# The first heads' copies moved to ScalarE, the clears to GpSimd, and the first weights' loads spread behind later heads

## The chip, the cores and the metric

One core of a Trainium2 chip (trn2) runs the whole program in one launch. The metric is device time in microseconds (us) of one execution; lower is better. The engines are named as in the profile: PE is TensorE's matmul, PEld its weight load, DVE is VectorE, ACT is ScalarE, POOL is GpSimd, SP is SyncE, which here only issues DMAs. Each engine works through its own list in order and is held by semaphores.

## What is computed

Block-causal attention over 32 (batch, head) pairs of 576 x 64, a top-2 mixture of 8 experts over 2304 tokens, and a dense two-layer block with the gate h * relu6(h + 3) / 6:

```python
def _attn_ref(q, k, v):                     # (4, 8, 576, 64)
    scores = scale * np.matmul(q, k.transpose(0, 1, 3, 2))
    mask = block_i >= block_j               # blocks of 64 positions
    scores = np.where(mask, scores, -1000000000.0)
    scores = scores - np.max(scores, axis=-1, keepdims=True)
    attn = np.exp(scores)
    attn = attn / (np.sum(attn, axis=-1, keepdims=True) + 1e-09)
    return np.matmul(attn, v)

def _moe_ref(x, w_gate, w_noise, noise, w1, w2):
    noisy_logits = x @ w_gate + np.log1p(np.exp(x @ w_noise)) * noise
    ... # two best experts of each token, softmax of their two logits
    h = np.maximum(x[mask] @ w1[e], 0.0)
    out[mask] += top2_w[mask, k, None] * (h @ w2[e])

def _moe2_ref(x, w_in, w_out):
    h = x @ w_in
    return (h * np.clip(h + 3.0, 0.0, 6.0) / 6.0) @ w_out
```

## The kernel before

The program has three stages: attention over 32 heads, the experts' tiles of 640 tokens, and the dense block in tiles of 384 tokens. The change touches only the start of the attention stage and the loads that run beside its first ten heads.

**A head on the engines.** PE computes scores twice for each head h. First come the *maxima* (`maxima(h, tiles)`, L1257): five products of the masked q and k at high precision part alone, in the order of query tiles 4, 3, 2, 0, 1. Each lands in a PSUM bank that DVE reads with a row maximum (`row_max`, L899, into `negmax`); PE may write tile 3 only after the maximum of tile 4, and so on, since two banks are shared by the five. Then `max_row(h)` (L1300, with the identity `ident_r`) turns the maxima into a row, ACT copies that row into `q_aux` (L716, L717), and the *scores* (`scores(h, parts)`, L1320 and L1321) are computed with keys on partitions, with the row as one more contraction. ACT takes their exponentials into `ex` (L726), and PE multiplies these with `v_aug` (`outputs`, L1337). `v_aug` holds v, a column of ones, and the products v times gates, which PE makes for a pair of heads at a time (`v_gates(pair)`, ten passes of L1269 out of `v_tr` and `gates`) and DVE copies into `v_aug` (L906). In PE's loop an iteration h holds the maxima of head h+2, the scores of head h+1 and the outputs of head h, woven together.

**What a head needs.** q and k are split in a high and a low part. ACT writes the high parts (`high_q`, L705, into `q_aux`; `high_k`, L710, into `k_hl`). POOL subtracts to get the low parts (`low_parts`, L597 and L604). A copy of k's high part in `k_aux` and of q's in `q_lh` is made by DMA for heads 2 and later (`copy_parts`, L415 and L416), and for heads 0 and 1 (`EARLY = 2`) by DVE from the raw q and k (`high_copies`, L856). The mask is 33 rows that POOL makes in two buffers of `stage` (four `affine_select`, L559 to L566, after DVE's clears L859 to L861); DVE copies them into the rings of heads 0 and 1 (`mask_rows`, L849), and SP sends them by DMA to heads 2 and 3 (L446). The padded columns of the buffers are cleared once, by DVE in `other_pads` (L872 to L885), which also places the gates (L891). It stands between the fourth and the fifth row maximum of head 0.

**Loads.** SP's list sets their order: heads 0 and 1, the gates, `v_tr` of pair 0, q and k of pair 1, v of pair 0, the mask rows, `v_tr` and v of pair 1, then four weight units of 512 KB each (L435, into `stage`, whose first two buffers hold the mask until it has been sent), and then the loop over heads from 2, in which head h's copies wait for ACT. In the loop an even head is followed by the next pair's q, k and `v_tr`, and from head 6 on by the v of pair h/2 - 1. POOL splits weight unit u into high and low parts (`split`) after the low parts of head 6 + 3u.

Of the kernel before, what the change touches and what calls it, by code (L numbers as in the profile page):

```python
# [5 lines left out]
P = 128  # L6
# [9 lines left out]
def build_attention_moe(nc, q_t, k_t, v, v_t, w_gates, noise, w1, w2, w_in, w_out, out):  # L16
# [69 lines left out]
    with ExitStack() as ctx:  # L86
# [136 lines left out]
        pads_ready = sem("pads_ready")  # L223
        gates_zeroed = sem("gates_zeroed")
# [6 lines left out]
        rows_zeroed = sem("rows_zeroed")  # L231
# [97 lines left out]
        SEND_AT = STEP_AT[0][8] + 5  # L329

# [41 lines left out]
        def _(sp):  # L372
# [78 lines left out]
            for u in range(STG):  # L451
                load_w((u, u, True), w_src(0, u))
# [89 lines left out]
        def _(pool):  # L542
# [8 lines left out]
            def then(ins):  # L551
# [58 lines left out]
            g.memset(ones[:], 1.0).then_inc(const_step, 1)  # L610
            steps[0] += 1
            pool.wait_ge(const_step, steps[0])
# [82 lines left out]
        def _(act):  # L695
# [40 lines left out]

            for h in range(3):
                high_q(h)
                high_k(h)
                if h == 0:  # L740
# [101 lines left out]
        def _(dve):  # L842
# [8 lines left out]
            def high_copies(h):  # L851


                wait_loaded(dve, h)
                for dst, src in ((k_aux[0:DH, h, 0:S], k_raw[0][0:DH, h, :]), (q_lh[DH:P, h, 0:S], q_raw[0][:, h, :])):
# [662 lines left out]
```

## Time and profile before

| | us |
|---|---|
| median of 3 runs | 1203.87 (1202.26 to 1205.24) |
| the profiled execution | 1199.28 |
| its span, first to last instruction | 1197.6 |
| PE busy in it | 1131.0 (94%) |
| DVE, ACT, POOL busy | 495.8, 406.1, 251.0 |

The profile is of one execution. The span is from its first to its last instruction; the rest, 1.7 us, lies around it. PE is the busiest engine, and its idle time is what can be gained without making it compute less. The durations of PE's rows overlap, since matmuls are pipelined; the chain of waits shows them laid end to end. The time of the profiled execution lies 4.6 us below the median of the three others, so a difference is worked out within the profile and then taken from the median.

### The profile page before, as it was taken

What the parts mean: (1) busy time and instruction counts of PE and PEld (TensorE: products, weight loads), DVE (VectorE), ACT (ScalarE), POOL (GpSimd) and SP (SyncE); (2) the same over time, 40 slices, a digit from 0 to 9 for tenths busy, and PEclk for the clock granted to TensorE, in tenths of its full rate; (3) what the DMA queues carried; (4) which work ended last, traced back from release to release, by engine and by line L of the source; (5) the groups of instructions that cost most, each with busy time, mean ns of one, the idle gap of its engine ahead of it and who ended that gap; (6) DMA issues with size and microseconds to landing.
All of it is one profiled execution on the core that took longest, in us unless ns stands there. A gap on an engine that the chain in (4) does not pass through costs nothing.

```text
span 1197.6 us, 18143 instructions
## 1 busy us (share of the span) xinstructions
PE 1131.0 (94%) x6622; PEld 1033.9 (86%) x6623; DVE 495.8 (41%) x1024; ACT 406.1 (34%) x759; POOL 251.0 (21%) x319
## 2 busy tenths in 40 slices
PE   3999999968999999999999999399999999999998
PEld 2999999957989898989898888289999999999997
DVE  6455556664242424343434343444333333333322
ACT  2555555412232323232323232333222222222222
POOL 6656566663010101010101010311010100100000
PEclk9999999987999999999999999689999999999999
DMA  9687777415343434343434353511011101100000
GB/s 234 143 193 186 187 173 166 110 24 194 121 154 128 145 131 145 126 153 118 158 114 158 114 158 114 204 50 30 33 36 44 33 21 44 35 26 0 27 1 27
DMA packets 84693, 127.45 MB, mean 106 GB/s; under 512 B 31452, under 2 KB 40924, under 8 KB 84640
## 3 DMA queue, kind: packets, MB, share of 16 engines
q1 hardware_dynamic: 71824, 95.01, 27.8%
q0 software_dynamic: 7440, 21.25, 6.2%
q10 hardware_dynamic: 5376, 10.49, 2.3%
q8 instruction: 32, 0.52, 0.2%
q14 instruction: 21, 0.17, 0.0%
HBM read 86.99 MB, written 30.54 MB: 98 GB/s over the span
## 4 chain that ended last, share of the span: by engine, by line
PE 93%; DVE 3%; DMA 1%; ACT 1%; issue 1%; POOL 1%; ACTq 0%; DVEq 0%; POOLq 0%
PE bank L1226 24%; PE bank L1225 24%; PE bank L1224 24%; PE bank L1337 9%; PE bank L1257 3%; PE bank L1321 2%; PE bank L1320 2%; PE bank L1269 2%; PE bank L1384 1%; PE bank L1300 1%; PE bank L1441 1%; DMA gb<-y_slots,route_tok 1%; DVE xtl L1120 1%; ACT xth L759 0%; PE bank L1288 0%
## 5 line engine op out<-in xcount | busy, mean ns | idle before, releaser
L1195 DVE SCALAR_TENSOR_TENSOR gg<-tt,bank 128x384 f32<-128x384 f32 x96 | 53.2, 554 | 208.1 <-ACT tt L822 208.1
L1337 PE MATMUL bank<-v_aug,ex 128*128 128x128 f32 x960 | 129.3, 277 | 0.0
L822 ACT ACTIVATE tt<-bank 128x384 f32<-128x384 f32 x96 | 47.2, 492 | 236.0 <-PE bank L1226 236.0
L1337 PEld LDWEIGHTS bank<-v_aug,ex 128*128 128x128 f32 x960 | 121.9, 192 | 2.4
L899 DVE TENSOR_REDUCE negmax<-bank 128x1 fp32r<-128x576 f32 (+4 forms) x160 | 83.7, 541 | 90.9 <-PE bank L1257 88.4
L726 ACT ACTIVATE ex<-bank 128x448 f32<-128x448 f32 (+2 forms) x128 | 61.0, 503 | 82.2 <-PE bank L1321 82.2
L1139 DVE SCALAR_TENSOR_TENSOR ht0l<-bank,ht0h 128x320 fp32r<-128x320 f32 x64 | 30.8, 491 | 140.0 <-ACT ht0h L775 140.0
L1224 PE MATMUL bank<-xth,wa 128*128 128x320 f32 x256 | 80.5, 314 | 1.5 <-DVE xtl L1120 1.5
L685 POOL DMA_INDIRECT ga<-y_slots,route_tok x18 | 17.9, 996 | 297.1 <-DVE x L1171 237.7
L1225 PE MATMUL bank<-xtl,wa 128*128 128x320 f32 x256 | 80.1, 313 | 0.0
L1226 PE MATMUL bank<-xth,wa 128*128 128x320 f32 x256 | 80.0, 313 | 0.0
L672 POOL COPY idx<-idx_all 128x5 int32 x8 | 1.5, 188 | 372.6 <-issue 372.6
L775 ACT ACTIVATE ht0h<-bank 128x320 fp32r<-128x320 f32 x64 | 27.3, 438 | 152.9 <-PE bank L1226 144.4
L1224 PE MATMUL bank<-xth,wb 128*128 128x320 f32 x256 | 79.0, 309 | 0.0
L1225 PE MATMUL bank<-xtl,wb 128*128 128x320 f32 x256 | 79.0, 309 | 0.0
L1226 PE MATMUL bank<-xth,wb 128*128 128x320 f32 x256 | 79.0, 308 | 0.0
L1257 PE MATMUL bank<-k_aux,q_aux 96*128 96x288 f32 (+2 forms) x192 | 60.3, 370 | 17.0 <-DVE k_aux L856 9.4
L1139 DVE SCALAR_TENSOR_TENSOR ht1l<-bank,ht1h 128x320 fp32r<-128x320 f32 x64 | 31.4, 491 | 108.5 <-ACT ht1h L775 108.5
L775 ACT ACTIVATE ht1h<-bank 128x320 fp32r<-128x320 f32 x64 | 28.1, 439 | 135.0 <-PE bank L1226 134.6
L1224 PE MATMUL bank<-x2t0h,wa 128*128 128x384 f32 x192 | 66.8, 348 | 1.5 <-DVE x2t0l L1177 1.5
L1226 PE MATMUL bank<-x2t0h,wa 128*128 128x384 f32 x192 | 65.8, 343 | 0.0
L1225 PE MATMUL bank<-x2t0l,wa 128*128 128x384 f32 x192 | 65.6, 342 | 0.0
(211 smaller groups left out, 2950.6 us busy)
## 6 DMA issues: line engine op xcount, KB each, us to landing
stage<-in_moe_w SPq DMA_DIRECT2D x64, 512.0 KB, 3.6
y_slots<-zeros SPq DMA_DIRECT2D x40, 256.0 KB, 3.8
k_raw<-in_k_t SPq DMA_DIRECT2D x30, 288.0 KB, 5.2
y_slots<-ybuf ACTq DMA_DIRECT2D x8, 768.0 KB, 3.6
v_tr<-in_v_t SPq DMA_DIRECT2D x16, 288.0 KB, 5.1
out<-obuf SPq DMA_DIRECT2D x6, 768.0 KB, 3.2
q_raw<-in_q_t SPq DMA_DIRECT2D x15, 288.0 KB, 4.0
k_aux<-k_hl SPq DMA_DIRECT2D x30, 144.0 KB, 3.0
```

Source lines behind the costliest of these rows:

```text
L726: a.activation(ex[h % 2][:, lo:hi], st_view(h, n, lo, hi), ACT.Exp, scale=SCALE).then_inc(exp_done, 1)
L775: a.activation(ht[f % 2][0][:, i * HALF:(i + 1) * HALF], bank[:, 5 + (SUB + n) % 3, 0:HALF], ACT.Relu).then_inc(h_hi, 1)
L822: a.activation(tt[:], bank[:, 3 + f % 4, 0:T2], ACT.Relu, bias=0.5, scale=1.0 / 6.0).then_inc(relu_ready, 1)
L899: d.reduce_max(negmax[h % 2][:, at[0], at[1]:at[1] + 1], max_view(t), AX.X, negate=True).then_inc(max_done, 1)
L1139: d.scalar_tensor_tensor(out=at[1], in0=bank[:, 5 + (SUB + n) % 3, 0:HALF], scalar=0.0, in1=at[0].bitcast(F32), op0=ALU.max, op1=ALU.subtr ...
L1195: d.scalar_tensor_tensor(out=gg[f % 2][:], in0=tt[:], scalar=1.0, in1=bank[:, 3 + f % 4, 0:T2], op0=ALU.min, op1=ALU.mult).then_inc(g_read ...
L1224: t_.matmul(dst, ah, bh, start=start, stop=False)
L1225: t_.matmul(dst, ah, bl, start=False, stop=False)
L1226: return t_.matmul(dst, al, bh, start=False, stop=stop)
L1257: last = t_.matmul(view[:, c0:c1], q_aux[0:MROW, r, t * P:(t + 1) * P], k_aux[0:MROW, r, c0:c1], start=True, stop=True)
L1269: last = t_.matmul(flat[:, VG_AT + t * 2 * G2:VG_AT + t * 2 * G2 + WN], v_tr[pair % 2][:, t * P:(t + 1) * P], gates[:, pair % DC, :], star ...
L1337: last = t_.matmul(bank[:, O_BANK + i, t * ON:t * ON + WN], ex[h % 2][:, at:at + P], v_all[pair % 2][:, v_at:v_at + WN], start=c == 0, sto ...
```

## The change

Seven edits, all at the start of the attention stage:

1. **Early copies by ACT.** DVE's `high_copies` is gone. ACT makes the same four copies (`early_k`, `early_q`) between its own `high_q` and `high_k` of heads 0 and 1.
2. **Clears by POOL.** `ones`, the padded columns of `q_lh`, `k_hl`, `v_tr`, `ex` and `k_aux` are cleared by POOL at the front of its list, eight memsets ahead of the mask's `affine_select`s.
3. **Two semaphores for the mask sources**, so that POOL's first pair of `affine_select`s needs only the first source cleared.
4. **`other_pads` is taken apart.** DVE clears and fills `v_aug[i]` (`clear_v`) after the fifth maximum of head i, for i = 0 and 1; the gates are placed after head 0's.
5. **`v_gates(0)`** stands in PE's list inside head 1's maxima, ahead of tile 1, and no longer ahead of head 1; DVE's copy of it comes after head 1's maxima and `clear_v(1)`. Head 1's maxima no longer wait for it, head 2's do.
6. **Loads.** q and k of pair 1 go ahead of `v_tr` of pair 0; the mask rows go ahead of v of pair 0; v of pair 1 goes behind head 3's copies.
7. **The first four weight units** are loaded behind the copies of heads 5, 6, 7 and 9, one each, and not ahead of head 2's copies.

```diff
             load_qk(0)
             sp.dma_start(gate_raw[:], w_gates).then_inc(gate_loaded, 16)
+            load_qk(1)
             load_vt(0)
-            load_qk(1)
-            load_v(0)
             sp.wait_ge(rows_made, 2)
...
+            load_v(0)
             load_vt(1)
-            load_v(1)
-            sp.wait_ge(rows_sent, 32 * (RING - EARLY))
-            sp.wait_ge(rows_placed, 2 * EARLY)
-            for u in range(STG):
-                load_w((u, u, True), w_src(0, u))
...
+                if h == 3:
+                    load_v(1)
...
+                if h in FIRST_AT:
+                    if h == FIRST_AT[0]:
+                        sp.wait_ge(rows_sent, 32 * (RING - EARLY))
+                        sp.wait_ge(rows_placed, 2 * EARLY)
+                    u = FIRST_AT.index(h)
+                    load_w((u, u, True), w_src(0, u))
...
-            pool.wait_ge(rows_zeroed, 2)
+            g.memset(ones[:], 1.0).then_inc(ones_ready, 1)
+            g.memset(q_lh[:, :, S:SP_].bitcast(F32), 0.0)
+            g.memset(k_hl[:, :, S:SP_].bitcast(F32), 0.0)
+            for i in range(2):
+                g.memset(v_tr[i][:, S:SP_], 0.0)
+                g.memset(ex[i][:, EXC:EXW], 0.0)
+            g.memset(k_aux[0:DH, :, S:SP_].bitcast(F32), 0.0).then_inc(side_pads, 1)
+            pool.wait_ge(side_pads, 1)
             mq, mk = [x[0:32] for x in mask_src]
+            pool.wait_ge(rows_zeroed[0], 1)
...
+            pool.wait_ge(rows_zeroed[1], 1)
             pool.wait_ge(rows_made, 1)
...
             for h in range(3):
                 high_q(h)
+                if h < EARLY:
+                    early_k(h)
                 high_k(h)
+                if h < EARLY:
+                    early_q(h)
...
-                high_copies(h)
...
+            def clear_v(i):
+                d.memset(v_aug[i][BLK:P, :, FULL, :], 0.0)
+                d.memset(v_aug[i][0:BLK, :, FULL, DH:ON], 0.0)
+                d.memset(v_aug[i][:, :, 0:FULL, DH:ON], 0.0)
+                d.memset(v_all[i][:, 2 * NT * ON:], 0.0).then_inc(v_cleared, 1)
+                dve.wait_ge(v_cleared, i + 1)
+                d.memset(v_aug[i][:, :, 0:FULL, DH:DH + 1], 1.0)
+                d.memset(v_aug[i][0:BLK, :, FULL, DH:DH + 1], 1.0).then_inc(v_pads, 1)
+                dve.wait_ge(v_pads, i + 1)
...
+                row_max(h, 3, 1)
+                if h < EARLY:
+                    clear_v(h)
                 if h == 0:
-                    other_pads()
-                row_max(h, 3, 1)
-                if h % 2 == 0:
+                    place_gates()
+                if h == 1:
+                    v_gates(0)
+                elif h % 2 == 0 and h > 0:
                     v_gates(h // 2)
...
                 if more:
-                    if h % 2 == 0 and h >= 0:
+                    if h == -1:
+                        v_gates(0)
+                    elif h % 2 == 0 and h >= 0:
                         v_gates((h + 2) // 2)
...
                     maxima(h + 2, (1,))
-                    if h == -2:
-                        v_gates(0)
```

On PE, from the last maximum of head 0 to the first scores, before:

```order
L1257 MATMUL bank<-k_aux,q_aux 128x256 [waits max_done]
L1269 MATMUL bank<-gates,v_tr 128x128 [waits gate_placed,max_done,vt_loaded0]
L1269 MATMUL bank<-gates,v_tr 128x128 x4
L1257 MATMUL bank<-k_aux,q_aux 128x288 [waits max_done,early_high,vg_done,rows_placed,hi_done]
L1257 MATMUL bank<-k_aux,q_aux 128x288
L1300 MATMUL bank<-ident_r,negmax 98x128 [waits ident_ready,max_done]
L1300 MATMUL bank<-ident_r,negmax 98x128 x3
L1257 MATMUL bank<-k_aux,q_aux 128x512 [waits max_done]
L1320 MATMUL bank<-q_lh,k_hl 128x384 [waits early_high,pads_ready,row_placed,lo_done]
```

and with the change, up to head 1's last maximum and from there to head 2's first:

```order
L1281 MATMUL bank<-k_aux,q_aux 128x256 [waits max_done]
L1281 MATMUL bank<-k_aux,q_aux 128x288 [waits early_high,max_done,rows_placed,hi_done]
L1281 MATMUL bank<-k_aux,q_aux 128x288
L1325 MATMUL bank<-ident_r,negmax 98x128 [waits ident_ready,max_done]
...
L1345 MATMUL bank<-q_lh,k_hl 128x384 [waits early_high,side_pads,row_placed,lo_done]
...
L1294 MATMUL bank<-gates,v_tr 128x128 [waits gate_placed,side_pads,max_done,vt_loaded0]
L1294 MATMUL bank<-gates,v_tr 128x128 x4
L1281 MATMUL bank<-k_aux,q_aux 128x256 [waits max_done]
...
L1281 MATMUL bank<-k_aux,q_aux 128x288 [waits max_done,rows_sent,vg_done,copied2,hi_done]
```

The products of gates and v have moved from ahead of head 1's first maximum to behind head 0's second piece of scores. On DVE, from the mask rows to head 1's first maximum, before (a row `x4` is four maxima; the memsets of `v_aug` are those of `other_pads`):

```order
L849 TENSOR_TENSOR k_aux<-stage 33x640 [waits rows_made]
L856 TENSOR_TENSOR k_aux<-k_raw 64x576 [waits head_loaded1]
L856 TENSOR_TENSOR q_lh<-q_raw 64x576
L899 TENSOR_REDUCE negmax<-bank 128x1 [waits max_ready] x4
L872 MEMSET q_lh 128x4x64
L873 MEMSET k_hl 128x4x64
...
L891 COPY gates<-gate_raw 64x4x16 [waits gate_loaded,gates_zeroed,pads_ready]
L891 COPY gates<-gate_raw 64x4x16
L899 TENSOR_REDUCE negmax<-bank 128x1 [waits max_ready]
L906 COPY v_aug<-bank 128x5x2x16 [waits vg_ready]
```

and with the change:

```order
L878 TENSOR_TENSOR k_aux<-stage 33x640 [waits rows_made]
L918 TENSOR_REDUCE negmax<-bank 128x1 [waits max_ready] x5
L895 MEMSET v_aug 64x2x96
L896 MEMSET v_aug 64x2x32
L897 MEMSET v_aug 128x2x4x32
...
L910 COPY gates<-gate_raw 64x4x16 [waits gate_loaded,gates_zeroed,v_pads]
L910 COPY gates<-gate_raw 64x4x16
L918 TENSOR_REDUCE negmax<-bank 128x1 [waits max_ready] x5
L895 MEMSET v_aug 64x2x96
...
L925 COPY v_aug<-bank 128x5x2x16 [waits vg_ready,v_pads]
```

All five maxima of head 0 now stand together, with the clears behind them, and the copy L925 (L906 before) stands behind head 1's maxima. SP, behind the copies of heads 5 and 6, with the change (before, the same list has no `stage<-in_moe_w` row here; its first four stand ahead of head 2's copies):

```order
L421 DMA k_aux<-k_hl 64x576 [waits hi_done]
L422 DMA q_lh<-q_aux 64x576
L441 DMA stage<-in_moe_w 128x1024 [waits rows_placed,rows_sent]
L421 DMA k_aux<-k_hl 64x576 [waits hi_done]
L422 DMA q_lh<-q_aux 64x576
L396 DMA q_raw<-in_q_t 64x2x576 [waits early_high,lo_done]
L398 DMA k_raw<-in_k_t 64x2x576 x2
L403 DMA v_tr<-in_v_t 128x576 [waits vg_ready]
L410 DMA v_aug<-in_v 128x4x64 [waits pv_ready]
L410 DMA v_aug<-in_v 128x4x64
L413 DMA v_aug<-in_v 64x2x64
L441 DMA stage<-in_moe_w 128x1024
```

Two of the four moved units are seen: one between the copies of heads 5 and 6, one behind the v that head 6 brings.

## Rows read from the trace of the kernel before

**Rows 1.** The page, busy time of each engine and its share.
```profile
PE 1131.0 (94%) x6622; PEld 1033.9 (86%) x6623; DVE 495.8 (41%) x1024; ACT 406.1 (34%) x759; POOL 251.0 (21%) x319
```
**Rows 2.** Windows: stretch, length, busy of PE, PEld, DVE, ACT, POOL, granted clock, DMA share, GB/s.
```profile
16.00:22.00 6.00, 1.80 (x4) 1.12 (x4) 4.68 (x25) 0.00 (x0) 5.68 (x8) 1.00 1.03 307
40.00:46.00 6.00, 6.00 (x51) 5.92 (x50) 3.44 (x9) 3.52 (x9) 3.10 (x4) 1.00 0.69 158
```
**Rows 3.** The chain of waits, 0 to 80 us: start, length, what (xN: so many pieces).
```profile
1.04 0.59 DVE stage L859
...
7.60 0.82 DVE k_aux L849
...
10.03 1.30 DVE q_aux L849
...
15.22 0.77 DVE negmax L899
...
18.22 0.27 DVE q_lh L872
...
21.76 0.43 DVE negmax L899
22.28 2.49 PE bank L1269 x10
...
25.26 0.83 PE bank L1257 x2
...
33.01 0.76 PE bank L1337 x6
...
36.84 1.12 PE bank L1269 x10
```
**Rows 4.** Timeline of DVE: start, length, line, operation, names, shapes.
```profile
4.36 0.80 DVE L864 MEMSET negmax<- 128x392 f32 x2
...
19.19 0.22 DVE L877 MEMSET v_aug<- 64x192 f32 x1
...
21.13 0.59 DVE L891 COPY gates<-gate_raw 64x64 f32<-64x64 f32 x2
```
**Rows 5.** Timeline of POOL and ACT at the start; brackets: idle before, and its releaser.
```profile
4.03 0.71 POOL L559 TENSOR_SCALAR_AFFINE_SELECT stage<-stage 32x640 f32<-32x640 f32 x1 [3.48 <-DVE stage L861]
...
5.05 0.68 ACT L705 ACTIVATE q_aux<-q_raw 64x576 fp32r<-64x576 f32 x1 [2.93 <-DMA k_raw<-in_k_t]
...
8.64 0.53 POOL L573 MEMSET gates<- 128x512 f32 x1
...
9.25 2.73 POOL L597 TENSOR_TENSOR q_lh<-q_raw,q_aux 64x288 fp32r<-64x288 f32 x2
...
12.94 0.68 ACT L705 ACTIVATE q_aux<-q_raw 64x576 fp32r<-64x576 f32 x1 [2.87 <-DMA k_raw<-in_k_t]
...
34.72 1.55 POOL L597 TENSOR_TENSOR q_lh<-q_raw,q_aux 64x288 fp32r<-64x288 f32 x2
```
**Rows 6.** Timeline of PE: head 0's scores, head 1's last maximum, head 2's first.
```profile
27.64 0.66 PE L1320 MATMUL bank<-q_lh,k_hl 128*128 128x384 f32 x1
...
30.12 0.41 PE L1257 MATMUL bank<-k_aux,q_aux 96*128 96x256 f32 x1
...
31.66 0.74 PE L1257 MATMUL bank<-k_aux,q_aux 96*128 96x288 f32 x2
```
**Rows 7.** Timeline of PE: the first use of pair 3's v.
```profile
74.81 0.88 PE L1337 MATMUL bank<-v_aug,ex 128*128 128x128 f32 x6
```
**Rows 8.** Line L407, 67 to 68 us: pair 3's last v load, and its landing.
```profile
L407 SPq DMA_DIRECT2D v_aug<-in_v x1: 612/612/612, 67.5 to 67.5; - x1
...
DMA to landing us min/median/max: 6.9/6.9/6.9
```
**Rows 9.** Windows, a stretch ahead of that load.
```profile
61.00:64.00 3.00, 3.00 (x23) 2.92 (x23) 2.56 (x9) 2.05 (x5) 2.48 (x4) 1.00 0.15 32
```
**Rows 10.** DMA, 20 to 27 us, when the four weight units move.
```profile
DMA packets 788, 2.08 MB, mean 298 GB/s; under 512 B 106, under 2 KB 106, under 8 KB 788
```

More of the change, by code:

```diff
@@ L223, in build_attention_moe @@
         pads_ready = sem("pads_ready")
+        side_pads = sem("side_pads")
+        v_cleared = sem("v_cleared")
+        v_pads = sem("v_pads")
+        ones_ready = sem("ones_ready")
         gates_zeroed = sem("gates_zeroed")
@@ L230, in build_attention_moe @@
         rows_sent = sem("rows_sent")
-        rows_zeroed = sem("rows_zeroed")
+        rows_zeroed = [sem(f"rows_zeroed{n}") for n in range(2)]
         noise_loaded = [sem(f"noise_loaded{b}") for b in range(B)]
@@ L329, in build_attention_moe @@
         SEND_AT = STEP_AT[0][8] + 5
+        FIRST_AT = (5, 6, 7, 9)
         EXP_PARTS = [(0, 448), (448, 896), (896, 1408), (1408, 1600)]
@@ L609, in _ @@
                 low_parts(h)
-            g.memset(ones[:], 1.0).then_inc(const_step, 1)
-            steps[0] += 1
-            pool.wait_ge(const_step, steps[0])
+            pool.wait_ge(ones_ready, 1)
             then(g.affine_select(out=before[:], in_=ones[:], compare_op=ALU.is_gt, fill=0.0,
@@ L735, in softplus, with early_k, early_q @@
                 a.activation(sp_[1][:], sp_[0][:], ACT.Ln, bias=1.0).then_inc(sp_done, 1)
+            def early_k(h):
+                a.activation(k_aux[0:DH, h, 0:S], k_raw[0][0:DH, h, :], ACT.Copy).then_inc(early_high, 1)
+            def early_q(h):
+                a.activation(q_lh[DH:P, h, 0:S], q_raw[0][:, h, :], ACT.Copy).then_inc(early_high, 1)
             for h in range(3):
                 high_q(h)
+                if h < EARLY:
+                    early_k(h)
                 high_k(h)
+                if h < EARLY:
+                    early_q(h)
                 if h == 0:
@@ L849, in mask_rows @@
                     d.tensor_tensor(dst[AUX:MROW + 1, r, :], mask_src[n], mask_src[n], ALU.max).then_inc(rows_placed, 1)
-            def high_copies(h):
-                wait_loaded(dve, h)
-                for dst, src in ((k_aux[0:DH, h, 0:S], k_raw[0][0:DH, h, :]), (q_lh[DH:P, h, 0:S], q_raw[0][:, h, :])):
-                    d.tensor_tensor(dst, src, src, ALU.max).then_inc(early_high, 1)
             for n, (src, fill) in enumerate(zip(mask_src, ((1.0, 0.0, 0.0), (NEG, 1.0, 0.0)))):
@@ L860, in _ @@
                 d.memset(src[32:33, 0:S], fill[1])
-                d.memset(src[32:33, S:SP_], fill[2]).then_inc(rows_zeroed, 1)
+                d.memset(src[32:33, S:SP_], fill[2]).then_inc(rows_zeroed[n], 1)
             d.memset(q_aux[0:DH, :, S:SP_].bitcast(F32), 0.0)
@@ L865, in _, with place_gates @@
             dve.wait_ge(pads_ready, 2)
+            for n in range(2):
+                dve.wait_ge(rows_zeroed[n], 1)
             for h in range(EARLY):
                 mask_rows(h)
-                high_copies(h)
-            def other_pads():
-                d.memset(q_lh[:, :, S:SP_].bitcast(F32), 0.0)
-                d.memset(k_hl[:, :, S:SP_].bitcast(F32), 0.0)
-                d.memset(k_aux[0:DH, :, S:SP_].bitcast(F32), 0.0)
-                for i in range(2):
-                    d.memset(v_tr[i][:, S:SP_], 0.0)
-                    d.memset(v_aug[i][BLK:P, :, FULL, :], 0.0)
-                    d.memset(v_aug[i][0:BLK, :, FULL, DH:ON], 0.0)
-                    d.memset(v_aug[i][:, :, 0:FULL, DH:ON], 0.0)
-                    d.memset(v_all[i][:, 2 * NT * ON:], 0.0)
-                    d.memset(ex[i][:, EXC:EXW], 0.0).then_inc(pads_ready, 1)
-                dve.wait_ge(pads_ready, 4)
-                for i in range(2):
-                    d.memset(v_aug[i][:, :, 0:FULL, DH:DH + 1], 1.0)
-                    d.memset(v_aug[i][0:BLK, :, FULL, DH:DH + 1], 1.0).then_inc(pads_ready, 1)
-                dve.wait_ge(pads_ready, 6)
+            def clear_v(i):
[7 more added lines that the diff above has]
+                dve.wait_ge(v_pads, i + 1)
+            def place_gates():
                 dve.wait_ge(gates_zeroed, 1)
@@ L1264, in v_gates @@
                 pe.wait_ge(vt_loaded[pair % 2], 16 * (pair // 2) + 16)
-                pe.wait_ge(max_done, 10 * pair + (2 if pair else 5))
+                pe.wait_ge(max_done, 10 * pair + (2 if pair else 7))
                 if pair == 0:
                     pe.wait_ge(gate_placed, 2)
+                    pe.wait_ge(side_pads, 1)
                 for t in range(NT):
@@ L1330, in outputs @@
                         pe.wait_ge(v_loaded[pair % 2], 48 * (pair // 2) + 48)
+                        if h == 0:
+                            pe.wait_ge(v_pads, 2)
                         pe.wait_ge(vg_done, pair + 1)
```

3 lines of the change are left out of this document (2 added, 1 removed).

## The prediction

> **What bounds the kernel now.** I read the page first: PE is busy 94% of the span [rows 1], so what can be won is PE's idle time, less what the change gives back. Then the windows: PE is busy 1.80 of 6.00 us from 16 to 22 us, and all of it from 40 to 46 us [rows 2]. So the start is bound by something else, and the steady part of the attention stage by PE. The chain of waits says what binds the start [rows 3]. PE has its first product ready early, but DVE takes head 0's first maximum only at 15.22 us, since it first makes the mask rows and the copies of both heads (10.03 to 15.22 are head 1's four operations). After four maxima DVE clears pads (18.22 to 21.76), then takes the fifth. Then PE multiplies gates and v (2.49 us), and head 1 starts at 25.26. Head 0's scores start at 27.64 and head 2's first maximum at 31.66 [rows 6], with PE filled from there on. Whatever makes head 2 start earlier is won whole, if what comes later keeps up. I follow the time of head 2's first product.
>
> **PE's clock in these rows.** Ten passes of gates and v take 2.49 us at 22.28 and 1.12 us at 36.84; from 33.01 on six passes take 0.76, the fast pace [rows 3]. By durations this is 1.2 GHz until about 33.0 and 2.4 GHz after, though the clock column reads 1.00 in both stretches [rows 2]. PE had been nearly always busy since 22.28 when it rose.
>
> **The mask rows (clears by POOL, split semaphores).** POOL is idle 3.48 us before its first affine_select at 4.03 [rows 5]. The eight memsets now lie there. They clear 1152 columns in all; at the 0.53 us for 512 of the gates' memset [rows 5], and 0.07 each to start, that is 1.19 + 0.56 = 1.75 us, from about 0.9 (DVE's first clear is at 1.04 [rows 3]) to 2.65. The first source is cleared by then, so the four affine_selects start at 2.65 rather than 4.03. They took until 7.60, 3.57 us [rows 3, 5]; now 2.65 + 3.57 = 6.2. DVE is through with its own clears at 4.36 + 0.80 = 5.16 [rows 4] and makes q's mask rows until 5.2 + 1.3 = 6.5 (1.30 is the row while POOL works, 0.82 the one while it hardly does [rows 3]), then k's until 7.4. ACT has the data at 5.05 and takes 0.68 a copy [rows 5]; the second of its list, `early_k`, ends near 6.4. PE starts near 7.4, against about 9.4.
>
> **The removed copies.** Head 1's mask rows follow at once on DVE: 7.4 + 0.9 + 1.35 = 9.65. The maximum of head 0 then starts at 9.65, against 15.22. The four copies on ACT cost it 4 x 0.6 = 2.4 us of time in which it waits anyway: until 12.94 for pair 1's q and k [rows 5], which are now issued 0.4 us earlier.
>
> **The removed pads.** Four maxima took 15.22 to 18.22, and the fifth needs 0.43 [rows 3]. Undisturbed, all five end at 9.65 + 3.00 + 0.43 = 13.1, and head 1's first product goes at 13.1, since it waits no longer for gates and v. Before: 25.26. So far 12.2 us.
>
> **What is added behind.** DVE now clears v_aug of head 0: the stretch 19.19 to 21.13 covers both heads and the pads of v_tr and ex, half of it is 0.97 us; then it places the gates, 0.59 [rows 4], with waits 1.65 us, to 14.75. Head 1's first product was ready after 0.83 [rows 3], at 13.95, so its maximum is 0.8 late and with it the product of tile 3 and head 0's scores. These came 27.64 - 25.26 = 2.38 after head 1's start [rows 3, 6]; now 13.1 + 2.38 + 0.8 = 16.3, which is 11.3 earlier. The row of maxima needs ACT, which has pair 1's three copies to make first: 12.9 + 1.8 = 14.7, plus 0.8 for the row, 15.5, still inside. POOL's low parts of head 0 start near 8 and need 2.73 + 1.55 at most twice the quiet pace [rows 5], so end near 12.5, inside too.
>
> **Gates and v** now lie in PE's full stretch: 2.49 us at the slow pace, 1.12 at the fast [rows 3]. I take 2.5, as the clock should be low then. Head 1's last maximum product, at 30.12 before [rows 6], comes at 30.12 - 11.3 + 2.5 = 21.3. DVE takes that maximum until 22.2, clears the second v_aug until 23.1 and copies gates times v until 23.6 (the 0.49 between 24.77 and 25.26 [rows 3]). Head 2's first product waits for this copy, and PE would reach it at 31.66 - 11.3 + 2.5 = 22.85 [rows 6]. That is a stall of 0.8. Head 2 starts at 23.65 instead of 31.66: **8.0 us earlier**.
>
> **The clock.** PE is slow for 1.3 us after head 2's start before (31.66 to 33.01). With the same amount of work done slowly it rises at 25 us, and nothing changes. I count 0.
>
> **A rule of the skill on shared access.** DVE's mask copy reads two operands in SBUF and took 1.30 beside POOL's subtraction, 0.82 without [rows 3]; POOL's two took 2.73 against 1.55 [rows 5]. The Trainium skill, "SBUF — State Buffer", section "Who interferes with whom", says that a DVE instruction with two SBUF inputs contends with a GpSimd instruction that reads SBUF, not with one that only writes, and that the one that is later waits for the whole of the other. The trace agrees that they disturb each other. By the rule k's mask rows of head 1 could wait for a whole POOL subtraction and end 0.3 later, so the gain would be 7.7 instead of 8.0; POOL's memsets beside DVE's clears would cost nothing.
>
> **The moved loads.** Ahead of head 2's copies they only free the queue: the copies are used only at 31.66 [rows 6]. Where they go to, they compete. Two units now lie between 55 and 64 us (behind head 6 and head 7), ahead of pair 4's v_tr and pair 3's v. A DMA pause of 0.85 x 3 = 2.55 us lies there [rows 9]. At 298 GB/s [rows 10] a unit of 524 KB takes 1.76 us, two 3.5, so 1.0 is left over; at 158 / 0.69 = 229 GB/s [rows 2] a unit takes 2.29, and 2.0 is left over. Pair 3's v lands at 67.5 + 6.9 = 74.4 [rows 8] and is used at 74.81 [rows 7], 0.4 to spare. The stall is 0.6 to 1.6; zero, if other loads move up in the meantime. I take 0.5. The first unit (head 5) falls in a stretch with a share of 0.69, the last (head 9) behind the tight load. SP's issues are the same in number.
>
> **Sum.** 8.0 - 0.5 = 7.5 us. On the profile's span that is 1197.6 - 7.5 = 1190.1, and on the median 1203.87 - 7.5 = **1196.4**. I carry the difference to the median, although the profiled execution lies 4.6 lower. The end of attention and the later stages keep their order and shift with it.
>
> **Rivals.**
> *POOL starts the mask late.* The order of both kernels shows an ISA instruction of POOL ahead of the first affine_select. Before, it is hidden in the 3.48 idle [rows 5]; now it stands behind the memsets. It costs between 0 and 4.03 - 0.9 = 3.1 us, and no row shows which. I take 0, since the affine_select followed DVE's clear at once. At 3.1 everything to head 2 comes 3 later: gain 4.5, **1199.4**.
> *The clock rises at its old time.* If it stays low to 33.0 instead of 25, 8 us run at 1.12/2.49 of the pace and 4.4 are lost: gain 3.1, **1200.8**. For it: PE is in pieces until 16.3. Against: it is as dense from there on as it was from 22.28 before. The Trainium skill, "TensorE: Matmul & The Clock Gate", section "What's actually happening", says that the number of slow matmuls at the start varies from run to run of one kernel; by that rule this case and the next share a good part of the chance.
> *The clock rises early*, with head 0's scores at 16.3: 7.3 us of slow work shrink to 3.3, and gain is 11.5, **1192.4**.
> *The gain is lost further on*, at a load or a chain that does not shift with PE, and all of it: **1203.9**. Against it: PE is full from 40 to 46 [rows 2].
> *Slower: the loads of heads 6 to 9 starve PE and its clock falls.* If v comes 1.6 late and PE drops to the low level for 10 us of work, that costs 10 x (2.49/1.12 - 1) = 12.2: 1196.4 + 1.1 + 12.2 = **1209.7**. It decides once 6 us of work run slowly. Against it: a stall of 1.6 is short; the one at the start that left PE slow lasted from 18.22 to 22.28, as the fifth maximum and the clears held it [rows 3].
>
> **How the numbers follow.** Forecast 0.50 (1194 to 1198.5), late mask 0.20, clock late 0.10, clock early 0.08, gain lost 0.07, slower 0.05. 0.3% is 3.6 us, about what a measurement can tell from no change. Faster by more: 0.50 + 0.18 + 0.03 + 0.08 = 0.79; slower 0.05; between 0.16. The range 1192.5 to 1201.0 leaves out the lost gain, the slower case and part of the early clock.
>
> **What would show it.** Head 0's first maximum near 9.7, head 1's first product near 13.1, scores of head 0 near 16.3, head 2 near 23.7, slow durations of PE until about 25, a wait of PE for DVE's copy of gates and v (0.8), one for pair 3's v (0.5), and an affine_select at 2.7. If that row is at 4 or later, the POOL rival holds. If head 2 is 8 earlier and the end is not, the gain was lost behind.

## The result, and the profile after

The changed kernel takes **1192.03 us** (median of 4 runs, 1190.58 to 1193.44), the kernel before 1203.82 beside it. The ratio is 0.990, 95% interval 0.9885 to 0.9919. The profiled execution took 1190.58 us, its span is 1188.9; before these were 1199.28 and 1197.6, so 8.7 us lie between the profiled executions and 11.8 between the medians.

In the sections below, "head 2 at t" means head 2's first maximum product on PE (two products of 288 columns), and "head 3 at t" the same of head 3. These two marks carry most of the argument.

The page of the changed kernel answers [rows 1]; PE is still the bound:

```profile
PE 1129.0 (95%) x6622; PEld 1031.5 (87%) x6623; DVE 491.2 (41%) x1013; ACT 408.0 (34%) x763; POOL 249.9 (21%) x326
```

Its windows answer [rows 2] (same columns): where PE was busy 1.80 of 6.00 us, it is busy all the time.

```profile
16.00:22.00 6.00, 6.00 (x25) 5.82 (x25) 2.10 (x6) 1.09 (x2) 5.58 (x10) 1.00 0.92 208
...
40.00:46.00 6.00, 6.00 (x54) 5.97 (x52) 2.33 (x7) 2.96 (x6) 5.78 (x9) 1.00 0.85 200
```

Its chain of waits answers [rows 3]:

```profile
7.92 1.34 DVE k_aux L878
9.29 0.77 DVE negmax L918
...
12.30 0.42 DVE negmax L918
12.82 0.22 DVE v_aug L895
...
13.70 0.37 DVE gates L910
14.10 0.72 DVE gates L910
14.86 0.77 DVE negmax L918
...
18.81 2.13 PE bank L1294 x10
...
23.07 0.50 PE bank L1281 x2
...
23.89 0.72 PE bank L1364 x6
```

Head 0's first maximum is at 9.29 where it was at 15.22. Head 0's fifth maximum ends at 12.72 where it ended at 22.19, since no clear stands before it. The ten passes of gates and v still run at the slow pace (2.13 in the chain), but the six passes behind head 2's start take 0.72 already. POOL's timeline answers [rows 5]:

```profile
1.83 0.30 POOL L572 MEMSET k_aux<- 64x256 f32 x1
2.56 0.71 POOL L576 TENSOR_SCALAR_AFFINE_SELECT stage<-stage 32x640 f32<-32x640 f32 x1 [0.42 <-DVE stage L883]
...
7.17 2.73 POOL L615 TENSOR_TENSOR q_lh<-q_raw,q_aux 64x288 fp32r<-64x288 f32 x2
```

PE's timeline answers [rows 6]: first product, head 1's first, head 0's scores, head 1's last maximum, head 2, head 3.

```profile
7.44 0.82 PE L1281 MATMUL bank<-k_aux,q_aux 96*128 96x288 f32 x2 [7.44 <-DVE k_aux L878]
...
12.88 0.82 PE L1281 MATMUL bank<-k_aux,q_aux 96*128 96x288 f32 x2 [0.61 <-ACT q_aux L721]
...
15.67 0.80 PE L1281 MATMUL bank<-k_aux,q_aux 96*128 96x512 f32 x1 [1.37 <-DVE negmax L918]
16.27 0.52 PE L1345 MATMUL bank<-q_lh,k_hl 128*128 128x384 f32 x1
...
20.60 0.56 PE L1281 MATMUL bank<-k_aux,q_aux 96*128 96x256 f32 x1
...
23.07 0.50 PE L1281 MATMUL bank<-k_aux,q_aux 96*128 96x288 f32 x2 [0.57 <-DVE v_aug L925]
...
30.64 0.51 PE L1281 MATMUL bank<-k_aux,q_aux 96*128 96x288 f32 x2
```

Head 2 is 8.6 us earlier (31.66 to 23.07). Head 3 is 9.05 earlier: it was at 39.69. Pair 3's v, which had 0.4 us to spare in [rows 7, 8], is issued at 58.4, lands 5.4 later (63.8) and is used at 65.75, so it has 2.0 to spare:

```profile
65.75 0.88 PE L1364 MATMUL bank<-v_aug,ex 128*128 128x128 f32 x6
...
L413 SPq DMA_DIRECT2D v_aug<-in_v x1: 612/612/612, 58.4 to 58.4; - x1
...
DMA to landing us min/median/max: 5.4/5.4/5.4
```

### The profile page after: what moved, and what is told of

Read it like the earlier page. It is cut to its first block, busy times and chain, and to the rows that moved or that the text cites. A ratio compares the mean times of both kernels' runs of the same rounds, so it can differ in the third digit from the quotient of the medians.

```text
span 1188.9 us, 18150 instructions
## 1 busy us (share of the span) xinstructions
PE 1129.0 (95%) x6622; PEld 1031.5 (87%) x6623; DVE 491.2 (41%) x1013; ACT 408.0 (34%) x763; POOL 249.9 (21%) x326
## 4 chain that ended last, share of the span: by engine, by line
PE 93%; DVE 3%; DMA 1%; ACT 1%; issue 1%; POOL 0%; DVEq 0%; ACTq 0%; POOLq 0%
PE bank L1249 24%; PE bank L1247 24%; PE bank L1248 24%; PE bank L1364 9%; PE bank L1281 3%; PE bank L1346 2%; PE bank L1345 2%; PE bank L1294 2%; PE bank L1411 1%; PE bank L1468 1%; PE bank L1325 1%; DMA gb<-y_slots,route_tok 1%; DVE xtl L1143 1%; ACT xth L788 0%; DVE negmax L918 0%
```

## The experiments

Two theories stand at the start. **Front**: the gain is the earlier start of head 2, and the copies by ACT and the placing of gates and v make it together. **Clock**: part of the gain is slow work of PE behind head 2's start, which the new kernel no longer has. A rival to both is the loads: that moving the weight units alone matters. No run takes the clears by POOL, the two semaphores of the mask sources or the order of the first loads (edits 2, 3 and 6) alone. All runs are compared with runs of the kernel before on the same chip; an interval is the 95% one.

**The two kernels again (e1, e2, later e15).** No edit.

> The kernel before, unchanged, to see what one execution of it is worth. The profiled execution of before took 1199.28, its four others 1202.3 to 1205.2; the kernel after gained 8.7 us by the two profiles and 11.8 by the medians. Theory A (the profiled execution of before was an unusual one, and the usual one loses 3 to 4 us in one place, at the start by a later clock or at the turn between attention and experts): a new profile shows a time of 1202 to 1205, and one stage 3 us or more longer than before. Theory B (scatter everywhere): it shows no single place. By both the ratio to the runs of before is 1.000 within 0.002.

> The changed kernel, unchanged. Theory C (the gain is what head 2 gained, 8.6 us, plus half a microsecond of clock, carried whole to the end): ratio 0.9925, 9 us. Theory D (the measured 11.8 us holds: the usual execution of before is worse than the profiled one by 3 us and the change cures that): ratio 0.990, 11.8 us.

Measured: e1 1202.22 us, ratio 0.9998; e2 1191.57, ratio 0.9905 (0.9892 to 0.9918). The kernel before, in another execution, has head 2 at 31.64, but stays slow 0.45 us longer behind it, and the rest behind head 3 is 1.45 us longer; no single place is 3 us longer, as Theory A asked. e2's interval leaves out the 0.9925 of Theory C, but e15 below measured 0.9926, so Theory D's 11.8 us are not settled either.

```profile
31.64 0.73 PE L1257 MATMUL bank<-k_aux,q_aux 96*128 96x288 f32 x2
32.17 0.81 PE L1300 MATMUL bank<-ident_r,negmax 128*98 128x128 f32 x4
32.77 1.42 PE L1337 MATMUL bank<-v_aug,ex 128*128 128x128 f32 x6
...
40.14 0.51 PE L1257 MATMUL bank<-k_aux,q_aux 96*128 96x288 f32 x2
```

**Is it the loads?** e3 puts the four weight units back ahead of head 2's copies in the changed kernel; e4 moves them away in the kernel before (the same lines the other way round).

```diff
...
+            for u in range(STG):
+                load_w((u, u, True), w_src(0, u))
...
-                if h in FIRST_AT:
...
-                    load_w((u, u, True), w_src(0, u))
```

> The changed kernel with its first four weight units loaded at the front again, ahead of head 2's copies. Theory C1 (the moved loads only free the queue, nothing waits for it): the same time as the changed kernel within 0.5 us, head 2 at 23.1 us. Rival C2 (the changed front needs the free queue: four units at about 1.5 us each hold back head 2's copies, the mask rows' use and pair 2's q and k): head 2 or 4 waits for a DMA, 1 to 5 us slower.

> The kernel before with only the four weight units moved behind the copies of heads 5, 6, 7 and 9. Theory C1: within 0.5 us of before, since DVE held the start. Rival L (my term of 0.5, and the slower case): PE waits for pair 3's v near 75 us, 0.6 to 1.6 us slower. Rival D2 (the extra 3 us in the medians come from the loads): 3 us faster.

Measured: e3 1200.57, ratio 0.9983 (0.9974 to 0.9991); e4 1201.82, ratio 0.9992 (0.9984 to 1.0001). So the move is worth 0.8 us in the old kernel (within its interval nothing) and 9 us in the new one, more than either expectation of e3 had. The chain of e3 shows where it begins: head 2 waits for its copies, which were issued behind the units (the last at 17.76, in the changed kernel at 14.39) and took 9.13 us.

```profile
15.22 0.34 SPq L441
...
17.76 9.13 DMA q_lh<-q_aux
26.89 0.09 issue
26.98 0.82 PE bank L1279 x2
```

In the profiles head 2 is 3.9 us later than in e2 (26.98 against 23.06) and head 3 6.8 later (37.44 against 30.61), since slow work and another wait follow; the last 2 of the 9 us are seen in the medians alone, and e3's profiled execution (1198.66) was one of its two fastest. e4 has head 2 at 31.64 like the kernel before, and more slow work behind it:

```profile
32.78 1.59 PE L1340 MATMUL bank<-v_aug,ex 128*128 128x128 f32 x6
...
40.90 0.51 PE L1260 MATMUL bank<-k_aux,q_aux 96*128 96x288 f32 x2
```

**Each part of the front.** e5 is the kernel before with only the early copies moved from DVE to ACT. e6 is the changed kernel with gates and v back ahead of head 1.

```diff
+                if h < EARLY:
+                    early_k(h)
...
-                high_copies(h)
```

```diff
-                    if h == -1:
-                        v_gates(0)
...
                     maxima(h + 2, (1,))
+                    if h == -2:
+                        v_gates(0)
```

> The kernel before with only the four early copies moved from DVE to ACT. By my sum this frees DVE of four operations ahead of the first maximum (0.78 + 0.78 + 1.26 + 1.26 = 4.1 us): head 0's first maximum at 11.1 us instead of 15.2, head 2 4.1 us earlier, ratio 0.9966, if nothing else is late. Rival (what the run with the loads at the front has shown: the weight units ahead of head 2's copies let these land only near 27 us): head 2 at 27.6, which is still 4.0 earlier than 31.7, so both say about 4 us; a gain well under 3 would say that ACT or POOL's low parts hold the scores.

> The changed kernel with the products of gates and v and their copy back ahead of head 1. By my sum DVE's clear and gates (1.65 us), ten passes (2.5) and the copy (0.5) then stand ahead of head 1's first product, so it comes at 17.4 instead of 12.9, but the ten passes, the 0.8 of the late maximum and the 0.6 wait are gone behind it: head 2 at 17.4 + 6.4 = 23.8 + 0 against 23.07, so 0.8 us slower than the changed kernel. Rival (the place of the gates carries the change's gain): 3 us or more slower.

Measured: e5 1200.83 (1197.7 to 1204.6), ratio 0.9991 (0.9981 to 1.0001), where 0.9966 was expected. In its profile head 0's first maximum is at 10.02 (11.1 was expected) and head 2 at 26.46, which is 5.2 earlier, but head 3 only 3.1 earlier (36.62), as ACT waits 2.60 us for pair 2's q and k. That profile is of the fastest of its twelve executions (1197.7); by the medians 1.6 us are won, and the interval takes in no gain. e6 1195.58, ratio 0.9937 (0.9925 to 0.9950), which is 0.0032 over e2's, some 4 us: the size that its rival named. Head 2 is at 24.48, 1.4 later than in the changed kernel, and head 3 at 33.63, 3.0 later. Of the 8.6 us to head 2, the early copies thus account for 5.2 in the old kernel and the place of the gates for 1.4 in the new one; the other 2.0 are left by difference, an estimate, for the edits that no run takes alone. Between the two heads e6 does slow work that the changed kernel doesn't:

```profile
15.09 2.48 PE L1291 MATMUL bank<-gates,v_tr 128*128 128x128 f32 x10 [2.82 <-DVE gates L910]
...
24.48 0.73 PE L1278 MATMUL bank<-k_aux,q_aux 96*128 96x288 f32 x2
...
25.62 1.59 PE L1361 MATMUL bank<-v_aug,ex 128*128 128x128 f32 x6
```

**More of the same.** e7 moves the placing of the gates and the clear of head 1's v into the gaps of head 0 and 1, so that DVE is free for head 1's first maximum; e8 also moves k's mask row of head 1 behind head 0's first maximum.

```diff
+                if h == 1:
+                    place_gates()
+                if h == 0:
+                    mask_rows(1, (1,))
                 row_max(h, 1, 3)
```

> The changed kernel with DVE's placing of the gates behind head 1's first maximum, where it waits for PE, and clear_v(1) ahead of head 1's last maximum. Both waits that the change made should go: 1.1 us before tile 3 of head 1 (14.86 to 13.75) and 0.6 us at head 2. Head 2 at 21.3 to 21.6 instead of 23.07: 1.5 us faster than the changed kernel if head 2's copies have landed by then; if they land at 22 or later, half of that. The clock may rise later with respect to the work, which would take 0.5 to 1 us back.

> As the run before, and DVE's mask rows of head 1's k behind head 0's first maximum. DVE waits 0.89 us there for PE; so head 0's maxima should end 0.5 to 0.9 us earlier again, and head 2 with them. If the ACT queue (pair 1's q and k at 12.2, then the row of head 0's maxima) holds the scores of head 0 from there on, nothing more is gained.

Measured: e7 1193.1, ratio 0.9918 (0.9906 to 0.9931), head 2 at 21.41, head 3 at 30.42; e8 1190.46, ratio 0.9893 (0.9879 to 0.9908), head 2 at 20.08, head 3 at 33.78. Head 2 comes 1.7 and 3.0 us earlier than in the changed kernel, and in both profiles the lead is used up at once. e8's profiled execution (1193.23) was the slowest of its four, the others took 1189.13 to 1190.56, so what follows here need not have happened in them. In e8, ACT waits for pair 2's q and k:

```profile
23.71 0.68 ACT L721 ACTIVATE q_aux<-q_raw 64x576 fp32r<-64x576 f32 x1 [3.16 <-DMA k_raw<-in_k_t]
```

and PE, behind a pause of 2.73, runs at half pace, though it had been fast:

```profile
20.74 0.88 PE L1369 MATMUL bank<-v_aug,ex 128*128 128x128 f32 x6
...
25.33 0.66 PE L1350 MATMUL bank<-q_lh,k_hl 128*128 128x384 f32 x1 [2.73 <-issue]
...
27.81 1.91 PE L1369 MATMUL bank<-v_aug,ex 128*128 128x128 f32 x8
29.52 2.34 PE L1299 MATMUL bank<-gates,v_tr 128*128 128x128 f32 x10
```

**The clock by itself.** Products of a constant tile by itself, into a bank that nothing reads, fill PE's waits. They compute nothing that is kept. e9 has them in the kernel before, e10 in the changed one.

```diff
+            def warm(n):
+                for _ in range(n):
+                    t_.matmul(bank[:, 7, 0:P], ones[:], ones[:], start=True, stop=True)
+            pe.wait_ge(ones_ready, 1)
+            warm(74)
```

> The kernel before with products of a constant tile by itself written on TensorE into a bank that nothing reads, where TensorE waits in the head: 74 of 128 columns ahead of its first product, 62 between head 0's first product and its last row tiles, 90 behind head 0's last product (the constant's memset stands first on GpSimd for it). They compute nothing that is kept. Clock theory (a part of the gain is that slow work after head 2 is gone): head 2's first product stays at 31 to 32 us, but its pair comes at 0.50 instead of 0.74 us and the sets behind it at full pace, so that head 3 starts at 37.5 to 38.5 instead of 39.7 to 40.9; ratio to before 0.997 to 0.999. Rival (the rise is not made by what TensorE does before): head 3 at 39.7 to 40.9, ratio 1.000.

> The changed kernel with such products: 56 ahead of its first product, 28 behind head 0's first product, 20 behind head 0's last. Clock theory: the scores and the ten gates passes (16.3 to 20.9, at half pace) come at full pace in part, head 2's first product at 21.5 to 22.5 instead of 23.06; then the load of pair 2's q and k, there at 23.5, holds ScalarE, and head 3 starts at 29.8 to 30.6: ratio to before 0.989 to 0.991, as the changed kernel or 0.5 us under it. Rival (the idle products come in the way of the first maxima, or the clock does not rise earlier): head 2 at 23 to 24, ratio 0.990 to 0.992.

Measured: e9 1201.25 (1198.11 to 1203.74), ratio 0.999 (0.998 to 1.000); e10 1193.71, ratio 0.9923 (0.9909 to 0.9936). Half of each expectation came. The clock does rise: e9's ten passes of gates take 1.35 instead of 2.49, and head 2 is at 28.53 instead of 31.64; e10's is at 20.94 instead of 23.06. But head 3 is at 41.83 and 32.38, later than without the idle products. ACT waited 2.86 and 3.48 us for pair 2's q and k, and the clock fell. e9:

```profile
22.37 1.35 PE L1270 MATMUL bank<-gates,v_tr 128*128 128x128 f32 x10 [1.09 <-DVE negmax L900]
...
28.53 0.50 PE L1258 MATMUL bank<-k_aux,q_aux 96*128 96x288 f32 x2
...
33.52 0.66 PE L1321 MATMUL bank<-q_lh,k_hl 128*128 128x384 f32 x1 [2.47 <-issue]
...
37.71 2.34 PE L1270 MATMUL bank<-gates,v_tr 128*128 128x128 f32 x10
```

So that test was not a clean one. e13 takes the load out of the way: e9 and e4 together.

> The kernel before with e9's idle products and the first weights' loads behind the heads' copies (e4), so that the second pair's q and k are issued 2 to 3 us sooner. Clock theory: that load no longer holds ScalarE, head 2's first product is at 28.5 us as in e9, its pair takes 0.50, no slow work follows, and head 3 starts at 35.9 to 36.5 us instead of 40.1 (e1) and 40.9 (e4), of which 3.2 us are the sooner head 2 and 1.0 to 1.5 the slow work behind it: ratio to before 0.995 to 0.998. Rival (the clock falls there by itself, or the load binds still): head 3 at 38 to 41, ratio 0.998 to 1.001.

Measured: 1195.79 (1195.26 to 1197.7), ratio **0.9955** (0.9942 to 0.9969), where e4 alone gave 0.9992 and e9 alone 0.999. Head 2 at 28.48, head 3 at 36.02, and nothing between them is slow:

```profile
28.48 0.50 PE L1261 MATMUL bank<-k_aux,q_aux 96*128 96x288 f32 x2
28.82 0.48 PE L1304 MATMUL bank<-ident_r,negmax 128*98 128x128 f32 x4
29.15 0.88 PE L1341 MATMUL bank<-v_aug,ex 128*128 128x128 f32 x6
...
36.02 0.51 PE L1261 MATMUL bank<-k_aux,q_aux 96*128 96x288 f32 x2
```

The median is 5.5 us under the kernel before, of which the moved loads alone are worth 0.8 (e4) and products that compute nothing the rest. From head 2 to head 3 it takes 7.54 where e4 takes 9.26. The clock theory holds, on one condition: no pause behind it.

**The loads of pair 2.** e11 is e8 with q and k of a pair on semaphores of their own, and `v_tr` of pair 1 loaded behind pair 2's q and k. e12 adds idle products to it. e14 is the changed kernel with the loads' edit alone. e15 and e16 are the changed kernel and e11 once more, on one chip.

```diff
-                sp.dma_start(q_raw[par][:], src[0]).then_inc(qk_loaded[par], 16)
+                sp.dma_start(q_raw[par][:], src[0]).then_inc(q_loaded[par], 16)
...
                         load_qk(pair + 1)
+                        if h == 2:
+                            load_vt(1)
```

> As e8 (gates and the clear of head 1's v in the gaps of the first head, head 1's mask row too), with q and k of a pair on semaphores of their own and the transposed v of pair 1 loaded behind the second pair's q and k. Load theory (e7 and e8 lost their lead to ScalarE's wait of 1.45 and 3.16 us for the second pair's q and k): that wait is under 1 us, TensorE's gap behind head 2's first products under 1 us, the clock does not fall there, head 3 starts at 27.5 to 29.0 instead of 33.78, and the ratio to before is 0.986 to 0.989. Rival (the queue is full whatever the order): q lands at 23 to 26 us still, head 3 after 31 us, ratio 0.989 to 0.992.

> As e11, with idle products: 56 ahead of the first product, 10 behind head 0's first product. Clock theory: head 2 at 18.5 to 20.0, head 3 at 26.5 to 28.5, ratio 0.984 to 0.988. Rival (loads bind): head 3 as in e11, ratio within 0.001 of e11.

> The changed kernel with only the loads of e11: q and k of a pair on semaphores of their own, the transposed v of pair 1 behind the second pair's q and k. TensorE reaches head 2 at 23.1 us, when the load is nearly there anyway: head 3 at 30.5 to 30.7 as in the changed kernel, ratio to e15 within 0.001. Rival (a wait there costs the changed kernel something the trace does not show): head 3 at 29.5 to 30.3, ratio 0.001 to 0.002 under e15.

> The changed kernel once more, beside e16: head 2 at 23.1, head 3 at 30.6, ratio to before 0.989 to 0.992.

> e11 once more: head 2 at 20.1, head 3 at 27.7 us. What follows head 3 costs 1159.5 us of span on a mean of twelve profiles, with 1.2 of scatter, so 2.9 us sooner there should be 2 to 3 us sooner at the end: ratio 0.0015 to 0.0025 under e15's. Rival (the rest gives it back): within 0.001 of e15.

| kernel | median | ratio to before (95%) | head 2 | head 3 |
|---|---|---|---|---|
| e11 | 1190.19 | 0.9904 (0.9889 to 0.9919) | 20.13 | 27.67 |
| e12 | 1190.69 | 0.9896 (0.9880 to 0.9912) | 20.52 | 28.14 |
| e14 | 1192.33 | 0.9926 (0.9913 to 0.9940) | 22.76 | 30.30 |
| e15 (the changed kernel) | 1192.98 | 0.9926 (0.9912 to 0.9939) | 23.09 | 30.64 |
| e16 (e11 again) | 1189.62 | 0.9898 (0.9884 to 0.9912) | 20.32 | 27.87 |

e11's ratio missed its expectation by 0.0014, and its heads came as expected. e12's idle products brought nothing, as its rival said (0.0008 from e11): its gates passes are slow still (2.33 us, 2.27 in e11), and behind head 2 there is no slow work left to save. The fast pace that its constant products had brought was gone behind a wait of 1.24 us:

```profile
8.83 0.73 PE L1290 MATMUL bank<-k_aux,q_aux 96*128 96x512 f32 x3 [0.28 <-DVE negmax L923]
10.79 0.58 PE L1290 MATMUL bank<-k_aux,q_aux 96*128 96x256 f32 x1 [1.24 <-DVE negmax L923]
```

e14 has head 3 at 30.30, within its rival's range, but its ratio is e15's. The 0.3 us are there at head 2 already, behind gates passes of 2.12 instead of 2.33, and ACT waits for pair 2's q in neither, so the loads' edit is worth nothing until PE comes early enough to wait for them. e15's ratio lies 0.0006 over its expected range. e16 is 3.4 us under e15 on one chip, which is 0.0028 in the ratios; their intervals just touch. It beats the kernel before; that it beats the changed kernel rests on this pair, as against the ratios of the first comparison (0.9902) and of e2 (0.9905) the difference is 0.0007 or less. Nor do the times show what the loads' edit is worth in the faster kernel: e8, which lacks it, has 0.9893, and e11 and e16 have 0.9904 and 0.9898, though head 3 is 6.1 and 5.9 us later in e8's profile. What the traces show is that the wait is gone. e16's ACT takes pair 2's q without a wait where e8's waited 3.16:

```profile
20.99 0.67 ACT L723 ACTIVATE q_aux<-q_raw 64x576 fp32r<-64x576 f32 x1
```

**What follows head 3 costs nearly the same in all of them.** Span less head 3's start is 1157.9 us before, 1158.3 after, and in the sixteen experiments from 1157.3 to 1161.3; the mean of all eighteen profiles is 1159.6. So head 3's start names the end to about 2 us, and a difference between two single profiles that is smaller than this cannot be told from the spread of the rest.

The stretch from head 2 to head 3 sorts the kernels:

| head 2 to head 3, us | kernels |
|---|---|
| 7.54 to 7.62 | after, e2, e11 to e16 |
| 8.03, 8.50, 9.26, 9.15 | before, e1, e4, e6: slow work behind head 2 |
| 9.01, 10.16, 10.46, 11.44, 13.30, 13.70 | e7, e5, e3, e10, e9, e8: a wait for pair 2's load, with slow work ahead of it in e3 and e5, and behind it in e8, e9 and e10 |

## Why the prediction was wrong

The forecast was 1196.4, with 1192.5 as the low end; it measured 1192.0. Direction, the path to head 2 and nearly every place on it were right. The size was not, and one sentence on the loads was wrong in its mechanism. Of the 4.3 us of the miss, 1.2 lie in the sum of the profile (0.6 more to head 2, 0.5 of the clock, 0.5 of the DMA term, less 0.4 that the rest took longer) and 3.1, the larger part, in carrying the difference to the median. The steps follow in the order of the prediction.

**Right, by place.** Where the forecast and the trace stand: affine_select 2.65 and 2.56; PE's first product 7.4 and 7.44; head 0's first maximum 9.65 and 9.29; end of the five maxima 13.1 and 12.72; head 1's first product 13.1 and 12.88; head 0's scores 16.3 and 16.27; gates and v 2.5 and 2.3; head 1's last maximum product 21.3 and 20.60; the stall for DVE's copy 0.8 and 0.57; head 2 23.65 and 23.07. The 8.0 us to head 2 were 8.6.

**The step that failed first is "The clock": "I count 0".** It took the end of the slow work from a single profile (1.3 us behind head 2) and had the new kernel do the same amount. The changed kernel has none left at head 2, so this term is between 0.5 us (8.03 less 7.57, the two profiles) and 1.7 (e4's 9.26 less 7.57), and e13, which differs from e4 by the idle products alone, shows it at its largest. The same work took 0.96, 1.42 and 1.59 for the six passes in three executions whose front is the same to 0.02 us. The Trainium skill, "TensorE: Matmul & The Clock Gate", section "What's actually happening", says that the number of slow matmuls varies from run to run of one kernel; the trace agrees. The prediction cited that rule for the late and the early rise, and then put a single number on the middle case. "The clock rises at its old time" (33.0 us) is false: the products are fast from 23.07 on. "The clock rises early" (1192.4, chance 0.08) came out near the measured time, but not as it was told: PE was slow from 16.3 through the gates passes and to about 22.4.

**The step that failed second is the DMA term, 0.5 us.** The stall for pair 3's v, worked out as 0.6 to 1.6, did not come: the last load lands in 5.4 us instead of 6.9, and has 2.0 to spare. Zero was named and not taken.

**The carrying to the median failed third, and cost most.** By the profiled executions' own times the sum gave 1199.28 - 7.5 = 1191.8, and 1190.58 was measured: 1.2 off. The other 3.1 us of the miss are how far each profiled execution stands under its median: 4.6 before, 1.45 after. The prediction saw the 4.6 and carried it over whole. e1's profiled execution, 1201.21, stands 1.0 under its median of 1202.22, so the profile before was of a quick execution. Part of that is the clock term again: e1 and e4 start head 3 0.45 and 1.2 us later than the profile before. By medians, before less after is 11.8, 11.0 (e2) and 8.3 (e15) in three comparisons; 8.6 to head 2 and 0.5 to 1.7 of clock make 9.1 to 10.3. Why the medians lie on both sides of that is not settled; the difference is within the 2 us by which the rest of the span varies.

**A wrong sentence with no effect on the sum.** "Ahead of head 2's copies they only free the queue: the copies are used only at 31.66." With the new front the copies are needed at 23.1, and e3 shows that the loads left there cost 9.0 of the 11.0 us (1200.57 against 1191.57). The prediction priced the places that the loads went to, and judged the place that they left by the old kernel's time for it. It is a failed step of the mechanism, hidden because the edit was part of the change. For the changed kernel without edit 7 the same working would have given some 8 us, and 2.05 were measured (1202.62 less 1200.57).

**The rivals.** "POOL starts the mask late" is false: the affine_select starts at 2.56, 0.42 us behind the last memset, and by the trace it is DVE's clear that releases it. "Gain lost further on" is false: span less head 3 is the same to 0.4 us. "Slower" is false: the loads of heads 6 to 9 starve nothing, and PE is busy all of the time from 46 to 110 us. But a like mechanism shows elsewhere, at pair 2's load in e8, e9 and e10. The rule on shared access was given 0.3 us more; k's mask row of head 1 took 1.42 beside POOL, 0.07 over the 1.35 counted. It took 1.41 beside POOL before, so the wait that the rule names stood in the rows already. The Trainium skill, "SBUF — State Buffer", section "Who interferes with whom", states an exclusive lock for the shared pair, and the wait for the whole instruction where DVE is in a two-port mode; the ends of the rows in the last section fit such a wait for this two-operand row too.

## What to carry to other kernels

Ask of a transfer that is moved not only what it meets where it goes, but when its old neighbours will be needed once the rest is faster: here the same move was worth under 1 us in one kernel and 9 in the other. When PE starts earlier, follow the loads that it reaches next: in the profiles of e7, e8 and e10 what was won at head 2 was lost to the wait for pair 2's q and k (in e8 and e10 to the slow work behind it too), and in e11's and e16's, with these loads moved, it was kept; the medians do not show this difference. Look at where the profiled execution stands among the others before a difference is carried from it. Where PE has short waits at a cold start, the slow work behind them is a term of its own and varies between executions; give it a range from more than one of them, and let it fall to zero only with no pause behind it.

## What the runs showed of the hardware

- **Some pauses take the clock back.** e9 and e8 ran fast (six passes 0.88), paused 2.47 and 2.73 us, and came back at half pace (384 columns 0.66 instead of 0.42) for some 6 us more. In e10 the pause was 2.05 us: the products behind it were fast for 1.1 us, and then slow for some 3.5, ten gates passes taking 1.96. Behind pauses of 1.29 (e7), 1.02 (e5) and 0.68 us (e3), the ten gates passes took 1.28, the fast pace. The length of the pause does not sort the cases by itself: e9 ran fast at 9.43 behind a pause of 1.75 us, e12 was slow at 10.79 behind one of 1.24, and e10, fast until 12.81, took 2.36 us for its next 20 constant products (28 of them had taken 1.74) with no wait over 0.70 ahead of them. e3, e5 and e9, which pause there and were timed 11 or 12 times, spread 5.4, 6.9 and 5.6 us between their fastest and slowest run, e1 in eleven runs 4.1; that the clock falls in some of their executions and not in others would explain it, and was not shown.
- **Short idle products raise the clock.** e9's PE has 74 constant products of 128 columns from 1.10 to 7.67 us, and was fast at its first real product at 9.43 (two of 288 columns in 0.50 us, 0.82 in the changed kernel at 7.44) and until the pause at 31 us. The kernel before came to that pace at about 33.
- **DVE and POOL can wait for each other's whole instruction.** Placing the gates (two copies of 64x64) took 1.13 us here and 0.59 in [rows 4]; the second, 0.72, ends at 14.82, and POOL's subtraction beside it ends at 14.77. The first, 0.37, ends at 14.07, and the subtraction beside that one at 14.03. The Trainium skill, "SBUF — State Buffer", section "Who interferes with whom", says that a DVE copy can enter a mode with both port pairs and that the later of the two engines then waits for the whole of the other's instruction; the ends agree with it. For the two-operand mask row DVE took 1.42 against 0.82, while POOL's two subtractions took 2.73 against 1.54. Their ends alternate:

```profile
7.10 0.82 DVE L878 TENSOR_TENSOR q_aux<-stage 33x640 fp32r<-33x640 f32 x1
7.17 1.40 POOL L615 TENSOR_TENSOR q_lh<-q_raw,q_aux 64x288 fp32r<-64x288 f32 x1
7.84 1.42 DVE L878 TENSOR_TENSOR k_aux<-stage 33x640 fp32r<-33x640 f32 x1
8.54 1.37 POOL L615 TENSOR_TENSOR q_lh<-q_raw,q_aux 64x288 fp32r<-64x288 f32 x1
```

They end at 7.92, 8.57, 9.26 and 9.91, each 0.65 to 0.69 us behind the end of the other engine's. That fits one at a time, each waiting for the whole of the other's. In the kernel before six instructions of the two engines in a row end the same way by turns, from 10.64 to 13.92 us, 0.61 to 0.69 apart.
- **The clock column can hide this.** In the windows of the changed kernel it reads 1.00 from 16 to 22 us, where ten passes of gates take 2.33, and 1.00 from 24 to 28, where the ten at 27.62 take 1.28. In e12 it reads 0.61 from 16 to 22, with the same slow passes. The durations tell the level; the column does so only at times.
